# Convolution and two mixtures of experts on one core: expert weights loaded earlier, each half of w2 loaded behind its windows, fewer filler matmuls, and constants set in another order

## The diff under test

Four edits. The raw weights of experts 0 and 1 are issued together, ahead of the loop of batches 1 to 3, and no longer behind two of the first batch's steps in that loop. Inside the loop the windows of a step are issued ahead of the half of w2, where they came behind it. GpSimd's constants are set in another order. TensorE's filler matmuls on a tile of ones, ahead of the first convolution, are 88 instead of 112, and the 24 behind it are gone.

```diff
@@ SyncE
             for q in range(2, GPB):
                 sp.wait_ge(conv_ready, q - 1)
                 load_windows(0, q)
+            load_weights(sp, 0, 0)
+            load_weights(sp, 1, 1)
             with sp.Fori(1, B) as b:
                 for q in range(GPB):
+                    sp.wait_ge(conv_ready, b * GPB + q - 1)
+                    load_windows(b, q)
                     sp.wait_ge(tr_ready, (b * GPB + q) * 3 - 3 * (GPB - 1))
                     load_w2_half(q, b * 2 + (q // 2 - 1))
-                    sp.wait_ge(conv_ready, b * GPB + q - 1)
-                    load_windows(b, q)
-                    if q % 2 == 1:
-                        with sp.If(b < 2):
-                            load_weights(sp, q // 2, q // 2)
@@ GpSimd
-            for t, v in ((ident[:], 0.0), (before[:], 0.0), (routerC[:], 0.0), (revv[:], 0.0), (score2[:], 0.0),
-                         (flag[:, 0, :], BIG), (flag[:, 1, :], 0.0), (order2[:], 0.5), (hot2_pad[:], 0.0),
-                         (fold[:, E, :, :], 0.0), (hot_pad[:], 0.0), (rows[:, :, :, D:ROW], 0.0), (x1B[:], 0.0),
-                         (filler[:], 0.0), (y_rows[:], 0.0), (s_rows[:], 0.0), (xkeep[:], 0.0)):
+            for t, v in ((ident[:], 0.0), (before[:], 0.0), (filler[:], 0.0), (y_rows[:], 0.0), (s_rows[:], 0.0),
+                         (rows[:, :, :, D:ROW], 0.0), (hot_pad[:], 0.0), (hot2_pad[:], 0.0), (order2[:], 0.5),
+                         (x1B[:], 0.0), (routerC[:], 0.0), (xkeep[:], 0.0), (fold[:, E, :, :], 0.0), (revv[:], 0.0), (score2[:], 0.0),
+                         (flag[:, 0, :], BIG), (flag[:, 1, :], 0.0)):
                 nc.gpsimd.memset(t, v).then_inc(consts_pool, 1)
@@ TensorE
             pe.wait_ge(ones_ready, 1)
-            with pe.Fori(0, 14):
+            with pe.Fori(0, 11):
                 for _ in range(8):
                     nc.tensor.matmul(bank[7][:, 0:128], ones[:], ones[:], start=True, stop=True)
             pe.wait_ge(win_zero, 3)
             for part in range(2):
                 conv(0, 0, part)
             halo(0, 0)
-            with pe.Fori(0, 3):
-                for _ in range(8):
-                    nc.tensor.matmul(bank[7][:, 0:128], ones[:], ones[:], start=True, stop=True)
             pe.wait_ge(consts_pool, 19)
```

## The program it belongs to

```python
def reference(x, weight, moe, moe2):            # x: 4 x 3584 x 192, weight: 8 x 7
    w = softmax(weight, axis=-1)                # one causal 7-tap filter for each of 8 heads
    x = causal_conv(x, w).reshape(14336, 192)   # head h filters columns 24h to 24h+23
    # first mixture: 8 experts, D=192, F=1024
    compute = x @ moe.w_skip > 0
    e = argmax(x @ moe.w_gate); p = softmax(x @ moe.w_gate)[e]
    x = where(compute, x + p * (relu(x @ moe.w1[e]) @ moe.w2[e]), x)
    # second mixture: every row, with an output gate
    e = argmax(x @ moe2.w_gate); p = softmax(x @ moe2.w_gate)[e]
    g = sigmoid(x @ moe2.w_output_gate)[e]
    return p * g * (relu(x @ moe2.w1[e]) @ moe2.w2[e])
```

## Where the time went without the edit

| what | value |
|---|---|
| time, median of 3 runs | 1128.66 us (1127.94 to 1132.0) |
| the profiled execution | 1132.0 us, span 1130.1 us |
| first filler matmuls | 1.73 to 10.70 us |
| first convolution matmul | 10.54 us |
| first scatter issued | 31.06 us |
| last scatter of the first stage issued | 175.17 us |
| PE busy | 1034.4 us (92%) |
| DVE, ACT, POOL busy | 725.9, 535.4, 408.0 us |
| granted clock, mean | 0.970 |

### One profiled run, no edit

One profiled execution on the slowest core, in us unless ns is written; L12 is line 12 of the kernel. 1 busy time (PEld: TensorE's weight loads), 2 busy tenths in 40 slices (PEclk: granted clock), 3 DMA queues, 4 the chain that ended last, 5 costly groups with the idle time before them and its releaser, 6 DMA issues.

```text
span 1130.1 us, 32516 instructions
## 1 busy us (share of the span) xinstructions
PE 1034.4 (92%) x8486; PEld 972.9 (86%) x8487; DVE 725.9 (64%) x2230; ACT 535.4 (47%) x1272; POOL 408.0 (36%) x488
## 2 busy tenths in 40 slices
PE   9989845898998889898599999999999999999997
PEld 8778745888888888788599999999999999999997
DVE  1557653777878778787746566565656656566554
ACT  3656631454544354444345454454545455454443
POOL 2677773343433343334313222222323223223212
PEclk9999976999999999999889999999999999999999
DMA  6897644433333334334243343433434243223231
GB/s 164 260 286 222 199 139 113 100 91 85 89 88 84 91 94 104 81 87 118 73 124 90 83 111 73 111 82 81 113 83 108 65 107 84 65 61 70 64 71 45
DMA packets 269763, 120.38 MB, mean 107 GB/s; under 512 B 179218, under 2 KB 262031, under 8 KB 269744
## 3 DMA queue, kind: packets, MB, share of 16 engines
q1 hardware_dynamic: 227240, 68.62, 27.9%
q0 software_dynamic: 14560, 29.34, 7.3%
q10 hardware_dynamic: 27944, 22.22, 7.2%
HBM read 87.29 MB, written 34.82 MB: 108 GB/s over the span
## 4 chain that ended last, share of the span: by engine, by line
PE 68%; DVE 11%; issue 9%; POOL 3%; ACT 3%; SPq 2%; DMA 2%; DVEq 1%; POOLq 0%; ACTq 0%
PE bank L1169 27%; PE bank L1158 21%; PE bank L1176 12%; PE bank L1149 3%; POOL buckets L477 3%; DVE hot_pad L893 2%; DVE hl L867 2%; DMA buckets<-rows,slot_i 2%; ACT y_part L623 1%; PE bank L1005 1%; DVE y_rows L938 1%; DVE xT L855 1%; SPq L364 1%; ACT rows L566 1%; PE bank L1026 1%
## 5 line engine op out<-in xcount | busy, mean ns | idle before, releaser
L1169 PE MATMUL bank<-w,hh 128*128 128x384 f32 (+1 forms) x1488 | 461.7, 370 | 51.7 <-DVE hl L867 51.7
L1176 PE MATMUL bank<-w,hl 128*128 128x192 f32 (+1 forms) x1488 | 371.8, 260 | 0.0
L1169 PEld LDWEIGHTS bank<-w,hh 128*128 128x128 f32 x1488 | 285.7, 192 | 59.7 <-DVE hl L867 58.6
L653 ACT ACTIVATE hh<-bank 128x512 fp32r<-128x512 f32 x372 | 219.9, 598 | 146.6 <-PE bank L1158 128.3
L1176 PEld LDWEIGHTS bank<-w,hl 128*128 128x128 f32 x1488 | 288.6, 194 | 0.1
L504 POOL DMA_INDIRECT out<-y_rows,out_i x120 | 117.3, 978 | 419.0 <-DVE y_rows L938 387.3
L867 DVE SCALAR_TENSOR_TENSOR hl<-bank,hh 128x512 fp32r<-128x512 f32 x372 | 240.0, 678 | 26.6 <-ACT hh L653 26.3
L1158 PE MATMUL bank<-xAh,w1h 128*128 128x256 f32 x744 | 219.8, 295 | 0.0
L623 ACT ACTIVATE y_part<-bank,xkeep 128x192 f32<-128x192 f32 (+1 forms) x186 | 68.9, 421 | 315.0 <-PE bank L1169 315.0
L1158 PE MATMUL bank<-xAl,w1h 128*128 128x256 f32 x744 | 210.2, 283 | 0.0
L1158 PE MATMUL bank<-xAh,w1l 128*128 128x256 f32 x744 | 210.0, 282 | 0.0
(11 more groups left out here) (175 smaller groups left out, 1346.1 us busy)
## 6 DMA issues: line engine op xcount, KB each, us to landing
xkeep<-buckets ACTq DMA_DIRECT2D x93, 212.0 KB, 2.8
xblocks<-buckets SPq DMA_DIRECT2D x570, 32.0 KB
xwin<-x SPq DMA_DIRECT2D x17, 672.0 KB
raw<-w_all SPq DMA_DIRECT2D x56, 192.0 KB
raw<-w_all SPq DMA_DIRECT2D x56, 128.0 KB
raw<-w_all SPq DMA_DIRECT2D x112, 64.0 KB
w_rawA<-w_all SPq DMA_DIRECT2D x16, 256.0 KB
w_rawB<-w_all SPq DMA_DIRECT2D x16, 128.0 KB
```

The source lines that it names most:

```text
L653: nc.scalar.activation(hh[:, 2 * c:2 * c + 2, :].rearrange("p c t -> p (c t)"), bank[c][:], ACT.Relu).then_inc(s["h_high"], 1)
L1169: return nc.tensor.matmul(bank[Y[h]][:, 0:2 * DS].rearrange("p (a d) -> p a d", d=DS)[:, :, 0:width], hh[:, j, t], w2[:, par, j, :, 0:widt ...
L1176: last = nc.tensor.matmul(bank[Y[h]][:, 0:width], hl[:, j, t], w2[:, par, j, 0, 0:width], start=False, stop=False)
```

## Expected

GpSimd's scatters were taken to bound the kernel where the change acts. From 1128.7 us, 0.2 off for the front and 2 added for the scatter gap gave 1130.5 us, range 1125 to 1137.

## Measured

Run time went up by 1.0%.

The changed kernel took 1141.81 us (median of 4 runs, 1140.26 to 1143.68), the kernel before beside it 1128.3 us. The ratio is 1.0104, with a 95% interval of 1.0064 to 1.0143, so it is slower by about 1%. The quotient of the two medians is 1.0120, inside that interval. Two more executions of the changed kernel, the profiled one and one of 1135.46 us, are not among the four; the median of all six is the same. The profiled execution took 1145.99 us with a span of 1144.2 us; that is 14.1 us over the span of before.

A forecast was written before the change was run, and what follows sets the result against it.

The forecast's parts named there:

- What bounds the stage: First stage: GpSimd's scatters end about 177 us whatever other engines do, unless the first comes at another time or a gap opens.
- its largest term, the gap: Scatters of the first stage, third step 3 to 6 us late: a gap of 1 to 3 us.
- When the half lands: Third step's half of w2: an estimated 14 us of transfer at 315 GB/s, started near 23.5, landing at 38 to 42 us.
- The slack: Third step's slots, ready at 45.16 and wanted at 49.1 us: 3.9 us of slack takes most of the lateness.
- The front: Around the first convolution: 24 filler matmuls less ahead of it give 0 to 0.4 us, the later 24 nothing.
- the constants' order: GpSimd's constants: the new order changes neither their number nor their sum.
- The strongest slower case: All 14 steps: every later half of w2 about a microsecond too late, slack used up, about 1142 us.
- slower by over 0.5%: Whole kernel: the outcome of a time more than 0.5% longer, given a chance of 0.17.

## Review

### Why the prediction was wrong

The prediction was 1130.5 us, with a range of 1125 to 1137, for a kernel that had taken 1128.7; the changed kernel took 1141.81 us. It was profiled twice, in two groups of runs. In the first profile the first scatter came 3.46 us late, in the second 0.30 us.

**The main cause.** The change is slower because the loads of one queue were put in an order that makes TensorE wait. In the third of 16 steps it transposes a half of w2 that the change issues behind the 3.67 MB of weights of experts 0 and 1 and a window load. In the first profile TensorE waited 8.4 us for it, its granted clock fell to the lower level during the wait, and GpSimd's scatters, which bound the first stage, got a gap of 9.5 us where 0.3 is usual. That gap is 9.2 of the 14.0 us by which the first stage ended later in this profile, and 8.6 of 11.1 us in the second. With the filler matmuls put back and only the loads and the constants changed the ratio was 1.0086 (1.0052 to 1.012), beside 1.0104 (1.0064 to 1.0143) and 1.0109 (1.0076 to 1.0141) of the whole change, measured twice. With this half alone moved ahead of the weights as well the ratio was 1.0044 (1.0018 to 1.0071), and the gap at the third step 3.9 us and no longer 10.8.

**What bounds the stage** was right. The prediction said that GpSimd's scatters run without a break once they have begun, so that only a later first scatter or a gap moves the end. In the first profile of the changed kernel the last scatter of the stage was issued 14.0 us later, and 3.46 us at the first one with 9.23 and 1.26 us of gaps are 13.95; the rest of the kernel took 955.0 us against 954.9. In the second profile the last scatter was 11.1 us late, of which the gaps made 10.1.

**The sum failed in its largest term, the gap.** The place was right and the size was not: the prediction put 1 to 3 us where 9.2 came in the first profile and 8.6 in the second (8.93 less the usual 0.30). It had the third step 3 to 6 us late, and its slots came 12.0 us late. Three parts of it were mis-sized. They are taken from the second profile.

- *When the half lands.* The prediction let 14 us of transfer, 4.4 MB at 315 GB/s, begin at 23.5 us, with a landing between 38 and 42 us. The first weights were issued at 24.54 us, and TensorE began on the half at 44.07 us, 8.7 us later than before, after a wait of 8.25 us. The rate was right: from 24.5 to 44.1 us the DMA engines moved 313 GB/s on the mean. The bytes were not: they moved 6.14 MB in that time. The 4.4 MB are the weights and one window load; left out were the half itself (0.39 MB), 0.97 MB on GpSimd's queue, which carries the scatters, and an estimated 0.3 MB of loads issued before the weights (the 5.12 MB of the loads' queue less what was issued in that time). SyncE also issued slowly behind the weights, 2.72 us for the window and 4.67 us for its four halos against 0.37 and 1.72 in quiet steps, so the half was issued only at 37.85 us. But in every 2 us from 24 to 42 us the DMA engines' share was 0.80 or more, so the slow issue went with full engines, and no run shows that it cost anything by itself.
- *What a wait does to the clock.* The prediction had no term for it. Before, the third step's slots were ready 9.80 us after its transposes of w2 began (35.36 to 45.16 us). Here it took 13.06 us (44.07 to 57.13). The granted clock was 0.50, which is 1.2 of the 2.4 GHz, from about 38 us, during the wait, to about 51 us. The difference lies in that stretch alone: TensorE's work up to the next convolution took 7.71 us (44.07 to 51.78) and 4.45 us before (35.36 to 39.81), and from there to the slots both took 5.35 us. The wait of 8.25 us so cost another 3.3. The start of that convolution in the kernel before, in a view that ends at 40 us:

```profile
39.81 0.45 PE L1005 MATMUL bank<-xwin,toep 128*128 128x168 f32 x2
```

- *The slack.* The prediction set it at 3.9 us, from the slots being ready to the scatter being due. A scatter that waits for its slots is issued 1.05 us after them (57.13 to 58.18 us). Before, the scatter went at 49.24 us with its slots ready at 45.16, so the slack was 3.0 us. The slots came 12.0 us late (57.13 against 45.16), 0.3 of that from the first scatter's own shift, and 11.7 less 3.0 is the gap of 8.6 us, but for rounding.

**The front**, which is the 24 matmuls fewer on a tile of ones ahead of the first convolution and the 24 taken out behind it, was predicted to give 0 to 0.4 us. The kernel with the filler edit alone had a ratio of 1.0017 (0.9986 to 1.0049), so no change is shown on the mean, and the prediction may stand. One run shows what it can cost, though: in the first profile of the changed kernel TensorE stood idle for 2.04 us between the filler and the first convolution, its clock then fell to 0.50 until between 21 and 22 us, and the first scatter was 3.46 us late. In the second profile, with 1.27 us between them, it was not. How often the first case comes was not measured. Of the constants' order no run shows an effect, though none changes it alone: the last of them is set at 6.04 us in both kernels.

**The strongest slower case** of the prediction named 1142 us, which is the measured time, but by another way: each of 14 later halves a microsecond late and the slack used up. In the changed kernel most of the loss came from one half, so that the number fits is luck. The other waits did come, 10.4 us over ten steps in the second profile, but they were nearly all covered; what they left, gaps of 1.01 and 1.09 us, stands behind two of them, of 1.72 and 2.08 us, after which the granted clock read 0.50 (from 76 to 78 us and from 158 to 160 us). Yet that way is real where it stands alone. With only the windows put ahead of w2, and the weights left where they were, the kernel took 1141.48 us, ratio 1.0082 (1.0057 to 1.0107), with eleven waits for w2, the longest of 2.7 us, and its gaps at the steps soon after the weights. The early weights alone had 1.0046 (1.0024 to 1.0068), with one wait of 6.75 us. The two do not add up to the 1.0086 of both together, though the intervals leave room for it. For slower by over 0.5% the prediction had 0.17: it had the wait and its place, and left it to a slack of a few microseconds that the uncounted bytes and the clock overran.

**What stays open.** The profile of the kernel with the windows ahead of w2 was of an execution of 1135.35 us, and its median was 1141.48 us. Where the other 6 us went is not shown. The stretch behind the last scatter took from 949.0 to 957.1 us over the eight profiles, kernel before included, and why it varies is not shown either.

### What to carry to other kernels

A load that is moved earlier on a shared queue can delay what is issued behind it, so list what each later load has to meet, and let the one with the nearest deadline go first. To say when a load lands, count every byte that moves until then and not only the loads ahead of it, here 6.14 MB and not 4.4. A wait of TensorE is to be priced with the low clock that comes with it, here 8.25 us of wait and 3.3 us on top. Slack is counted to the moment at which the consumer can really start, and not to the end of the instruction that feeds it.

### What the runs showed of the hardware

Issuing is not free of the transfers. SyncE's four halo DMAs took 5.57 us to issue behind the weights and the windows in the changed kernel, and 1.72 us in a quiet step. The Trainium skill, DMA: Bandwidth & Descriptors, section "Queues, rings and completion order", says that SyncE owns one row of rings, one on each DMA engine, and that an engine takes its ring's descriptors in order. The traces fit this, though they do not show the rings one by one: the half of w2 issued at 41.76 us behind the weights let TensorE start only at 47.42 us, while the engines moved 384 GB/s from 42 to 44 us and 354 from 44 to 46 us.

The granted clock fell behind some short idle times of TensorE and not behind others. Behind waits for w2 of 1.72 and 2.08 us it read 0.50 for some microseconds in the second profile of the changed kernel, and behind 1.80 us in the first. In the kernel with both load edits and the old filler it stayed at 1.00 behind one of 1.61 us. The idle time at the front did both, and there the filler comes in. The pace of the filler matmuls shows when it rises, which was earlier in the first profile of the changed kernel than in the second. Here are stretches of the first profile:

```profile
4.00:5.00 1.00, 1.00 (x16) 1.00 (x14) 0.98 (x1) 0.00 (x0) 1.00 (x8) 1.00 1.07 363
5.00:6.00 1.00, 1.00 (x22) 1.00 (x20) 0.00 (x0) 0.00 (x0) 0.81 (x7) 1.00 0.22 50
```

and of the second:

```profile
6.00:7.00 1.00, 1.00 (x12) 1.00 (x10) 0.41 (x4) 0.00 (x0) 0.86 (x4) 1.00 0.00 0
7.00:8.00 1.00, 1.00 (x19) 1.00 (x16) 0.00 (x0) 0.00 (x0) 1.00 (x3) 1.00 0.08 17
```

The pace goes from 12 matmuls in a microsecond to about 22 between 4 and 5 us in the one and after 7 us in the other, though the granted clock reads 1.00 throughout, so at the start of a span that column does not tell the pace. Where it rose early the 88 matmuls ended at 8.16 us and the first convolution began after an idle 2.04 us:

```profile
10.20 3.64 PE L1006 MATMUL bank<-xwin,toep 128*128 128x168 f32 x16 [2.04 <-issue]
```

Its 16 matmuls took 3.64 us, and the granted clock was 0.71 from 11 to 12 us and 0.50 from 12 us on. In the second profile, with 1.27 us of idle time, and in the kernel with the filler edit alone, with 1.04 us, they took 2.52 us at 1.00. The Trainium skill, TensorE: Matmul & The Clock Gate, "Part 1: The HAM clock gate", says that the point at which the clock rises differs from run to run of one kernel, and these two profiles agree. A filler of fixed count is therefore a filler of variable length: the 88 matmuls took 6.42 us in one profile and 7.71 in the other.
